# Another order in front of unit 1: key and value products, query loads and one early product

**Trace summary.** The page is one execution under the profiler, slowest core; times in us unless marked ns, Lnnn a source line. Parts: engine busy times, 40 slices in busy tenths (PEclk is TensorE's granted clock), DMA queues, the critical chain, the costliest instruction groups (busy, mean ns, idle before and its releaser), DMA issues.

```text
span 897.0 us, 16376 instructions
## 1 busy us (share of the span) xinstructions
PE 869.5 (97%) x5843; PEld 840.3 (94%) x5843; DVE 648.8 (72%) x1268; ACT 514.2 (57%) x1039; POOL 19.5 (2%) x69
## 2 busy tenths in 40 slices
PE   7679999999999999999999999999999999999998
PEld 5568998999999999999999999987999999999998
DVE  4666788783787894577995888974777894676673
ACT  4555666563666574555584655663666674656453
POOL 1100110000000000000000000000000000000000
PEclk9989999999999999999999999999999999999999
DMA  8817227888377584436484677889557586435276
GB/s 305 288 33 269 95 94 268 320 303 307 128 250 252 196 284 135 140 128 218 152 273 135 210 248 264 277 303 319 156 184 247 200 281 179 144 131 212 93 245 196
DMA packets 99664, 189.81 MB, mean 212 GB/s; under 512 B 7040, under 2 KB 49280, under 8 KB 99584
## 3 DMA queue, kind: packets, MB, share of 16 engines
q1 hardware_dynamic: 99504, 188.71, 62.4%
q10 hardware_dynamic: 80, 0.07, 0.0%
HBM read 146.28 MB, written 42.47 MB: 210 GB/s over the span
## 4 chain that ended last, share of the span: by engine, by line
PE 90%; DMA 3%; DVE 3%; issue 1%; ACT 1%; SPq 1%; POOLq 0%; DVEq 0%; POOL 0%; ACTq 0%
PE psum L988 57%; PE psum L1074 10%; PE psum L1072 9%; PE psum L1024 5%; PE psum L1027 4%; DMA wo<-wo_dram 3%; PE psum L915 2%; PE psum L892 1%; PE psum L928 1%; PE psum L872 1%; DMA kv_in<-in_v_dram 1%; DVE x_lo L1544 1%; SPq L729 0%; DVE sum_sq L1437 0%; ACT x_hi L1210 0%
## 5 line engine op out<-in xcount | busy, mean ns | idle before, releaser
L988 PE MATMUL psum<-x_hi,w_hi 128*128 128x384 f32 x1008 | 342.7, 340 | 6.0 <-DVE x_lo L1544 5.4
L988 PE MATMUL psum<-x_hi,w_lo 128*128 128x384 f32 x1008 | 339.2, 336 | 0.0
L988 PE MATMUL psum<-x_lo,w_hi 128*128 128x384 f32 x1008 | 338.6, 336 | 0.0
L988 PEld LDWEIGHTS psum<-x_hi,w_hi 128*128 128x128 f32 x1008 | 189.9, 188 | 12.2 <-DVE x_lo L1544 7.0
L988 PEld LDWEIGHTS psum<-x_lo,w_hi 128*128 128x128 f32 x1008 | 190.2, 189 | 2.3
L988 PEld LDWEIGHTS psum<-x_hi,w_lo 128*128 128x128 f32 x1008 | 190.0, 188 | 0.0
L1257 ACT ACTIVATE h_parts<-h 128x384 fp32r<-128x384 f32 x178 | 92.6, 523 | 79.2 <-PE psum L1074 25.1
L1539 DVE TENSOR_TENSOR w_lo<-s_raw,w_hi 128x512 fp32r<-128x512 f32 x144 | 98.8, 687 | 48.2 <-ACT w_hi L1196 47.9
L1539 DVE TENSOR_TENSOR w_lo<-w_raw,w_hi 128x512 fp32r<-128x512 f32 (+1 forms) x144 | 79.6, 553 | 71.3 <-ACT w_hi L1196 71.3
L1585 DVE TENSOR_TENSOR h_parts<-h,h_parts 128x384 fp32r<-128x384 f32 x178 | 96.8, 553 | 22.6 <-ACT h_parts L1257 22.3
L1074 PE MATMUL psum<-wo,h_parts 128*128 128x256 f32 x756 | 91.0, 283 | 0.0
(11 more groups left out here) (98 smaller groups left out, 820.7 us busy)
## 6 DMA issues: line engine op xcount, KB each, us to landing
wo<-wo_dram SPq DMA_DIRECT2D x60, 512.0 KB, 5.2
s_raw<-s_dram SPq DMA_DIRECT2D x48, 512.0 KB, 4.4
wo<-wo_sums_dram SPq DMA_DIRECT2D x48, 512.0 KB, 4.5
s_dram<-s_raw SPq DMA_DIRECT2D x24, 512.0 KB, 4.8
wo_dram<-wo SPq DMA_DIRECT2D x24, 512.0 KB, 5.2
wo_sums_dram<-h_parts SPq DMA_DIRECT2D x12, 1024.0 KB, 7.6
w_raw<-in_moe_w_a_dram SPq DMA_DIRECT2D x18, 512.0 KB, 3.5
w_raw<-in_moe_w_b_dram SPq DMA_DIRECT2D x18, 512.0 KB, 3.4
```

The source lines that it names most:

```text
L988: last = pe.matmul(to[:, 0:HT], w[:, u % 2, at, c, :], xx[:, i, c, :], start=(OPENS[i] and c == 0 and n_pass == 0), stop=(c == 1 and n_pas ...
```

**Timings so far.**

| what | before |
|---|---|
| median of 3 runs (lowest to highest) | 897.37 us (896.37 to 898.32) |
| profiled execution: its own time, its span | 898.77 us, 897.0 us |
| busy share: PE, PEld, DVE, ACT, POOL | 97%, 94%, 72%, 57%, 2% |
| PE busy, 25 to 30 us of the span | 2.23 us of 5 |
| PE busy, 45 to 50 us | 1.56 us of 5 |
| PE busy, 50 to 60 us | 9.68 us of 10 |
| PE busy, 90 to 110 us | 20.00 us of 20 |
| granted clock, 40 to 45, 45 to 50, 50 to 60 us | 0.69, 0.84, 0.72 |
| chain of waits, by engine | PE 90%, DMA 3%, DVE 3%, issue 1%, ACT 1% |
| of it the products, L988 | 57% of the span; 3,024 matmuls |

**Reference program.**

```python
kv = np.einsum('bhsd,bhse->bhde', k, v)
out = np.einsum('bhsd,bhde->bhse', q, kv)
rms = np.sqrt(np.mean(out * out, axis=-1, keepdims=True) + 1e-06)
x = (out / rms * g_norm)              # then tokens x (heads * features)
x = (x @ w_a) * (x @ w_b) @ w_out                   # layer 1
return (sigmoid(x @ w_gate) * (x @ w_val)) @ w_out  # layer 2
```

**Modification.** Keys times values of batch 0's second group of heads move from behind attention step 1 to the front of step 0, and their copies from step 1 to step 0; those of batch 2 move from slot 10 (in unit 1) to slot 1 (in unit 0). Batch 1's queries are loaded in two parts: the first places between the two halves of its keys and values, the rest only after all of its keys and values have landed. Unit 1's first product stands in front of unit 0's second one. Token block 4 is split before block 5, and the sums and splits around it, and two weight splits of unit 1, change their slots. Two warm-up multiplications are added in front and one behind the first keys-times-values is dropped. The two statements of an early step's `sum_squares` and `prepare` on VectorE change places.

```diff
--- before.py
+++ after.py
@@ -77,12 +77,12 @@
     FIRST_TILE_STEPS = STEPS + HEAD_GROUPS
 
     LATE = 7
-    KV_PIECE_AT = {1: ((0, 1),), 4: ((1, 0), (1, 1))}
+    KV_PIECE_AT = {4: ((1, 0), (1, 1))}
 
     BOTH = slice(0, 2)
-    KV_COPY_AT = {1: ((0, slice(1, 2)),), 4: ((1, BOTH),)}
-
-    QUERY_BEHIND = {1: (2, 3), 2: (4,), 4: (5, 6)}
+    KV_COPY_AT = {0: ((0, slice(1, 2)),), 4: ((1, BOTH),)}
+
+    QUERY_BEHIND = {1: (2, 3), 2: (4,), 3: (5,), 4: (6,)}
     X_BEHIND = {3: (0,), 4: (1,), 6: (2, 3)}
     EARLY_BATCHES = 2
 
@@ -90,23 +90,23 @@
 
     FIRST = 6
     W_SUMS_AT = {-1: ((0, 0), (0, 1), (0, 2), (0, 3)), 2: ((1, 0), (1, 1)), 3: ((1, 2), (1, 3))}
-    W_HI_AT = {-1: ((0, 0), (0, 1), (0, 2), (0, 3)), 3: ((1, 0),), 4: ((1, 1),)}
-    W_LO_AT = {-1: ((0, 0), (0, 1), (0, 2), (0, 3)), 3: ((1, 0),), LATE: ((1, 1),)}
-
-    X_FIRST = (0, 3, 1, 2, 5, 4, 6)
-    T_SUMS_AT = {LATE + 1: (0,), LATE + 3: (1,), LATE + 4: (2,), LATE + 5: (3,)}
-    X_HI_AT = {4: (0,), LATE: (3,), LATE + 1: (1,), LATE + 3: (2,), LATE + 4: (5,), LATE + FIRST: (4,), LATE + FIRST + 2: (6,)}
-    X_LO_AT = {5: (0,), LATE: (3,), LATE + 2: (1,), LATE + 3: (2,), LATE + 4: (4, 5), LATE + 5: (6,)}
-
-
-    KV_LATE_AT = {10: 2, 18: 3}
+    W_HI_AT = {-1: ((0, 0), (0, 1), (0, 2), (0, 3)), 3: ((1, 0), (1, 1))}
+    W_LO_AT = {-1: ((0, 0), (0, 1), (0, 2), (0, 3)), 3: ((1, 0),), LATE + 2: ((1, 1),)}
+
+    X_FIRST = (0, 3, 1, 2, 4, 5, 6)
+    T_SUMS_AT = {LATE + 1: (0,), LATE + 3: (1, 2), LATE + 4: (3,)}
+    X_HI_AT = {4: (0,), LATE: (3,), LATE + 1: (1,), LATE + 3: (2,), LATE + FIRST: (4,), LATE + FIRST + 1: (5,), LATE + FIRST + 2: (6,)}
+    X_LO_AT = {5: (0,), LATE: (3,), LATE + 2: (1,), LATE + 3: (2,), LATE + 4: (4,), LATE + 5: (5, 6)}
+
+
+    KV_LATE_AT = {1: 2, 18: 3}
     QUERY_AT = {4 + 15 * n // 4: LATE + n for n in range(ALL_STEPS - LATE)}
     ATTEND_AT = {k + 1: s for k, s in QUERY_AT.items()}
     X_AT = {k + 5: s for k, s in QUERY_AT.items()}
 
     OUT_FROM = 8
     X_AT_FIRST = min(X_AT.values())
-    WARM_UP = 2
+    WARM_UP = 4
     PAIR_COLS = R * DH
     assert 2 * DH == P and 2 * ROWS == P and BATCHES % 2 == 0 and HEADS * DH == D and ROWS * R == SEQ
     assert R == QUARTERS * PLACES + 1 and HT % ROWS == 0
@@ -435,7 +435,10 @@
             return (0, 1, 2, 3, 4, 5, 6) if u else (0, 3, 1, 2, 4, 5, 6)
 
         def made(u, i):
-            return 7 * u + product_order(u).index(i) + 1
+
+            if u < 2:
+                return 1 + ((0, 0), (0, 3), (1, 0), (0, 1), (0, 2), (0, 4), (0, 5), (0, 6), (1, 1), (1, 2), (1, 3), (1, 4), (1, 5), (1, 6)).index((u, i))
+            return 7 * u + i + 1
 
         def w_groups(u):
             z = u % 2
@@ -735,15 +738,17 @@
                     load_keys(b, pair_)
                     if b == 0 and pair_ % 2:
                         load_queries(b, pair_ // 2)
+                    if b and pair_ == 1:
+                        load_some_queries(b, slice(0, PLACES))
                 if b == 0:
                     load_unit(1)
-                else:
-                    load_some_queries(b, slice(0, PLACES))
-                    load_some_queries(b, slice(PLACES, R))
                 if b == 0:
                     for half in range(2):
                         sp.dma_start(g_col[half * DH:(half + 1) * DH, :],
                                      g_norm.rearrange("(p a) -> p a", a=1)).then_inc(g_loaded, 16)
+
+            sp.wait_ge(kv_loaded[HEAD_PAIRS - 1], 64)
+            load_some_queries(1, slice(PLACES, R))
             for pair_ in range(HEAD_PAIRS):
                 load_keys(2, pair_)
             for group in range(HEAD_GROUPS):
@@ -1086,28 +1091,29 @@
                 warm_up()
             pe.wait_ge(identity_done, 1)
             keys_times_values(0, 0)
-            warm_up()
             transpose_q(0)
             transpose_q(1)
+            keys_times_values(0, 1)
             for s in range(LATE):
                 attend(s)
                 for ahead in X_BEHIND.get(s, ()):
                     transpose_x(ahead)
+                for ahead in QUERY_BEHIND.get(s, ()):
+                    transpose_q(ahead)
                 for piece in KV_PIECE_AT.get(s, ()):
                     keys_times_values(*piece)
-                for ahead in QUERY_BEHIND.get(s, ()):
-                    transpose_q(ahead)
 
             product(0, 0, 0)
             transpose_x(LATE - 3)
             transpose_x(LATE - 2)
             product(0, 0, 3)
             transpose_x(LATE - 1)
+            product(0, 1, 0)
             for tau in range(ALL_TILES):
                 for v in range(UNITS):
                     behind = [project(tau, q) for q in steps_behind(tau, v)]
                     for i in product_order(unit(tau, v)):
-                        if tau + v or i not in (0, 3):
+                        if 7 * unit(tau, v) + i not in (0, 3, 7):
                             product(tau, v, i)
                         if tau == 0:
                             late(v, i)
@@ -1332,7 +1338,7 @@
                     gate = ACT.Copy if layer == 0 else ACT.Sigmoid
                     behind = late if tau == 0 else nothing
                     if b_unit:
-                        act.wait_ge(product_done, 7 * (u - 1) + 7)
+                        act.wait_ge(product_done, made(u - 1, 6))
                         if g:
                             act.wait_ge(h21_ready, g)
                         act.activation(c_a[:, 1, :], product_bank(u - 1, BANK_B)[:, 0:HT], gate).then_inc(c21_a_ready, 1)
@@ -1650,8 +1656,8 @@
             for s in range(LATE):
                 if s:
                     invert(s - 1)
+                prepare(s)
                 sum_squares(s)
-                prepare(s)
                 for b, groups in KV_COPY_AT.get(s, ()):
                     copy_kv(b, groups)
                 if s:
@@ -1668,7 +1674,7 @@
                 def last_h1(j):
                     u = unit(tau, 2 * j + 1)
                     to = h1_place(tau, j, 1)
-                    dve.wait_ge(product_done, 7 * u + 7)
+                    dve.wait_ge(product_done, made(u, 6))
                     dve.wait_ge(c21_a_ready, u // 2 + 1)
                     dve.tensor_tensor(to, product_bank(u, BANK_B)[:, 0:HT], c_a[:, 1, :], ALU.mult).then_inc(h21_ready, 1)
```

**After the run.** New time over old: 0.9888, so faster.

| what | before | after |
|---|---|---|
| median (lowest to highest), four runs each | 896.87 us (895.69 to 898.32) | 885.66 us (885.32 to 889.90) |
| ratio of after to before, 95% interval | | 0.9888 (0.9858 to 0.9917) |
| profiled execution: its own time, its span | 898.77, 897.0 us | 889.90, 888.1 us |
| mean granted clock of that execution | 0.994 | 0.995 |
| mean granted clock of the other three after | | 0.998, 1.000, 0.999 |

The kernel became 11.2 us faster. The profiled execution after was the slowest of its four, so the two traces show 8.9 us. A fifth execution after, not in the median, took 887.75 us at a mean granted clock of 0.996.

A forecast was written before the change was run, and what follows sets the result against it. Up to about 70 us the tensor engine was held by its waits, behind that busy nearly without a break. About 4 us from the front and 4.5 from filled gaps made 8.5 us less: 888.9 us, range 884.0 to 894.5.

The forecast's parts named there:

- Time won before 70 us stays won: Whole kernel: behind about 70 us the tensor engine is busy nearly without a break, so earlier gains should last.
- The front gives 3.5 to 4.5 us: Batch 1's keys: issued about 3 us sooner, ending the 2.77 us wait; VectorE and ScalarE cap the gain at 3.5 to 4.5 us.
- The 0.99 us in front of the third attention step: Before the third attention step: a wait for the copies of batch 0's second keys product, 0.99 us, that should go.
- The fill of the gaps gives 4 to 5 us: Between 46 and 50 us: moved work fills waits of 1.47 and 2.30 us for token splits; 4 to 5 us gained.
- Batch 2's keys product costs 4.0 us where it stands, and stands in a gap afterwards: At 64.04 us: 2.32 us plus idle 1.41 and 0.33 us, 4.0 us in all; moved into the token-split waits.
- Splitting block 4 before block 5 gives 0.9 us: Token splits: block 4 before block 5 gives back some 0.9 us against the delays from the moved work.
- The product behind batch 2's keys starts 1.2 us later: Unit 0: a cost set against the fill, the product called the third starting about 1.2 us later.
- Unit 1's first product is worth its 1.0 us: Unit 1's first product, six matmuls taking 1.0 us, moves earlier and fills an earlier wait.
- A higher clock could add 2 us: Between 40 and 60 us: a clock above the 0.69 to 0.84 of before could add 2 us.

**Why the kernel became faster, and where the prediction was right and wrong.**

The main cause is that TensorE stands idle less between the first products of unit 0 and in unit 1, and with that runs less of its work at half the clock. From the first product to a fixed place in unit 1 the kernel needs 26.9 us where it needed 33.7: 3.8 us less idle time, and 3.0 us less busy time for the same work, at a granted clock of 0.94 after 0.85. The idle time fell where the token splits come in a better order (2.30 us to 0.67), where moved work fills a wait (1.47 us to none) and where batch 2's keys product no longer stops for instructions (1.41 us to none); new waits around the end of unit 0, 1.2 us together, took a part back. With everything but the front part of the change (the earlier second keys product of batch 0, and the queries of batch 1 in two parts around its keys), the kernel took 886.9 us against 896.3 us, 9.4 us less; with the front part alone 894.4 us, 1.9 us less.

The prediction: 888.9 us, range 884.0 to 894.5. Measured: 885.66 us. The direction and the place of the larger part were right, two of its steps were not.

- *Time won before 70 us stays won.* Right. From the fixed place in unit 1 to the end all eight traces need 825.3 to 827.7 us.
- *The front gives 3.5 to 4.5 us, because batch 1's keys come sooner and the 2.77 us idle before them goes.* Wrong, in size and in mechanism. The front alone gave 1.9 us (ratio 0.9979, 0.9959 to 0.9999, which is 0.1 to 3.7 us). The idle time was no wait for keys: it fell between the 85th and the 86th of 144 matmuls, whereas the program waits for the keys ahead of the 73rd. TensorE had no instructions. The packet that brought them started between 26.8 and 27.0 us, at the end of the traffic of the query loads, and none had started in the 1.9 us before. The step that failed was to read "issue" as the DMA that seemed to be next. The idle did go, to between 0 and 0.2 us with the new front, but a new wait of 1.6 us for the copies of the keys and, in most executions, one of up to 0.6 us for the queries of batch 1, which now stand between its keys, took most of it. The 0.99 us in front of the third attention step, which should go as well, did not: in its place stands a wait of 1.09 us for the copy of the transposed queries.
- *The fill of the gaps gives 4 to 5 us.* Right that the larger part lies there, too small by half: 9.4 us. Its parts, as far as they can be told apart:
  - *Batch 2's keys product costs 4.0 us where it stands, and stands in a gap afterwards.* The first half is right: put back, it took 4.1 us there. The second is not: in its new place it costs 2.0 us, as unit 0's fourth product starts 12.3 us behind the first one with it and 10.3 us without. What the move is worth is not settled: 4.2 us by the medians, 3.0 us by the ratios, whose intervals overlap, and 1.4 us by the traces up to the fixed place in unit 1. About 1.4 us is the stop for instructions that it has in unit 1 and does not have in its new place.
  - *Splitting block 4 before block 5 gives 0.9 us.* Too small: the new order of sums and splits alone gave 2.6 us (ratio 0.9973, 0.9958 to 0.9989). The wait in front of unit 0's fifth product, which needs block 4, fell from 2.30 to 0.67 us.
  - *The product behind batch 2's keys starts 1.2 us later* (the prediction called it the third; it is unit 0's fourth in order of time). Right, counted from the first product: 12.3 us behind it after 11.1 us before. By the clock of the trace it started at 46.55 us after 46.71 us, as the front was ahead by 1.4 us.
  - *Unit 1's first product is worth its 1.0 us.* Far too small: put back alone it cost 5.7 us (4.3 us by the ratios). It delays batch 2's keys product, which runs through 288 instructions in 2.3 us, until a packet of instructions is in: that packet starts between 41.8 and 42.2 us, the product at 44.27 us. Without it that product started at 38.88 us and stopped 3.34 us for instructions, and the clock fell in the gap. With the early product still put back, but the loads that filled the DMA engines held back as well, the stop was 0.54 us and the time 886.3 us, 5.0 us less (ratios 0.9878, 0.9857 to 0.9899, and 0.9936, 0.9916 to 0.9956). That leaves 0.6 us by the medians, and nothing by the ratios, for the product itself, though the held loads were not tried with it in place.
- *A higher clock could add 2 us.* Borne out as far as it can be read. In the stretch from the first product to the fixed place in unit 1 TensorE was busy 23.0 us where it had been busy 26.0 us with the same work, and the granted clock there was 0.94 after 0.85; so up to 3.0 us go to the clock. Over 15 runs the kernel before had a mean granted clock of 0.993, the kernel after 0.995 to 1.000 in five. The runs of the kernel before differ among themselves by about 0.4 us for each 0.001 of clock (a line through 15 and through 13 of them), which puts some 2 us of the 11.2 on the clock. Both are estimates. The fuller stretch and the higher clock came together, and no run varied one without the other.

That the time fell into the range is partly luck: the front was put about 2 us too high and the fill about 5 us too low, and the two errors took from each other.

The Trainium skill, in the page "Runtime: NRT & Kernel Launch", section "Instruction fetch mechanics", says that each engine's instructions are refilled in 16 KiB blocks of 256 by a DMA queue that its sequencer drives. The trace agrees: 47 packets of 16 KB, 249 matmuls and weight loads for each. The same section says that the fetch is hidden because instructions are issued more slowly than they are filled. Here the measurement differs: a keys product is 288 matmuls and weight loads in 2.3 us, and in six of the eight profiled kernels it stood still for 0.2 to 2.8 us in that of batch 1, in six for 0.5 to 3.3 us in that of batch 2.

What stays open: when a packet of instructions is asked for. Data traffic is not the only reason for a late one. In its old place batch 2's keys product stopped for 0.97 to 1.45 us in four kernels, and its packet started 0.8 to 1.5 us behind the product's start, although nothing had moved on the DMA engines between the two. And a packet can start in full traffic: with the fill but the old front, one went out between 22.6 and 22.8 us with data at 100% of the engines, 0.8 to 1.0 us behind the start of batch 1's keys product, and the stop was 1.76 us instead of 2.77. So how much of the 2.77 us was the query loads is not shown. The place of the block's border in the product is a natural reason, but it was not tested by itself.

**What to carry to other kernels.**

Take an idle time marked "issue" that begins inside a group of like instructions, with no wait in the program there, as a possible lack of instructions: look for the packet of the instruction queue, and at what fills the DMA engines ahead of it. Dense runs of very small matmuls should not start while bulk loads saturate the engines, and loads that are not needed soon should be held back behind them. When two pieces of work are moved into one gap, price them together: one may fill the gap and leave the other to cost its full time, or be what makes the other's place a good one. Putting either back alone shows it.

**What the runs showed of the hardware that was not expected.**

- TensorE's instructions can be held up by data. With the DMA engines at 100% the packet started 2.7 to 3.1 us behind the start of a product of 64x64 matmuls and the engine stopped for 3.34 us; with the engines idle it started within 0.5 us and the stop was 0.54 us.
- From the start of the packet to the next matmul there lay 2.0 to 2.5 us, of which the packet itself takes 0.95 us (14.8% of 16 engines for 0.4 us): 26.8 to 27.0 and 29.18 us in the kernel before, 41.6 to 42.0 and 44.08 us without the early product, 41.0 to 41.4 and 43.37 us with the loads held.
- The clock fell in one such stop, and not behind another. In the 3.34 us that end at 44.08 us the granted clock went to half, the lower level of 1.2 GHz, and a pass took 0.32 us instead of 0.17 until about 53 us (granted clock 0.50 from 44 to 50 us, 0.59 from 50 to 54 us). Behind the 2.77 us in the kernel before it was 1.00 from 29.2 to 41.8 us.
- The same four transpositions ran without a stop in one execution and with one of 1.14 us in another (the front alone, and the kernel after, where a packet of instructions had started between 18.4 and 18.6 us, 2.3 to 2.5 us ahead of the next matmul), and the same 32 attend matmuls took 1.97 us at the full clock and 3.59 us at a granted clock of 0.51.
- Kernels with the same front started the first product up to 3.6 us apart in their profiled executions (30.77 to 34.24 us with the new front, 32.02 to 35.62 us with the old), so a difference of 1 to 2 us in the front can't be read from one trace of each.
